# Attention and two MLPs in one block, outputs staged in x, and an MLP chain one chunk deeper

## The edit

The block of the attention and that of the MLPs become one: each engine runs its attention part and then its MLP part, without a common border. What the border guarded gets waits of its own. Layer 1 writes its outputs to y, which lies where x_hi lies, in place of the staging tile, and the waits for the staging slots go. `LAG` goes from 3 to 4: TensorE runs `up` four chunks ahead, and the other engines prepare chunk f + 3 in the step of chunk f. In each step the rounding to g_hi and the subtraction to g_lo come before that preparation. The first four increments of s_hfree move from VectorE's queue to TensorE's.

```diff
+        y = nc.alloc_sbuf_tensor_at("y", [P, DK * TOK], F32, offset=(nc.sbuf_base + 31) // 32 * 32)
         x_hi = sb_in(outer, "x_hi", [P, DK * TOK], F32R)
...
+            ALL_HALVES = turned(HEADS - 1)
...
-            block = att.enter_context(nc.Block())
-            @block.sync
-            def _(sp):
+            def attention_sync(sp):
...
-            LAG = 3
+            def y_rows(t, d):
+                return y[:, bass.ds(t * NT + d * TOK, NT)]
+
+            LAG = 4
...
-            block = mlp.enter_context(nc.Block())
-            @block.sync
-            def _(sp):
+            def mlp_sync(sp):
...
                 for u in range(2):
-                    sp.sem_inc(s_out[u], 16)
-                for u in range(2):
                     sp.wait_ge(s_den[u], 16 * PAIRS)
+                sp.wait_ge(s_copied, 3)
                 load(w_in1, w_out1, EARLY, EARLY)
...
-                        sp.dma_start(out[row:row + P, :], stage[:, d % 2]).then_inc(s_out[d % 2], 16)
+                        sp.dma_start(out[row:row + P, :], y_rows(t, d)).then_inc(s_out, 16)
...
                     pe.wait_ge(s_hfree, chunk(layer, t, f) + 1)
+                    if layer == 0 and isinstance(t, int) and t == 0:
+                        if f == 0:
+                            pe.wait_ge(s_xlo, PAIRS - 1)
+                            pe.wait_ge(s_a_free, ALL_HALVES)
+                        if f == 2:
+                            pe.wait_ge(s_plo, KC * HEADS - 1)
...
                 pe.sem_inc(s_down, 2)
+                pe.sem_inc(s_hfree, 4)
                 for f in range(LAG):
                     up(0, 0, f)
...
-                            act.wait_ge(s_out[d % 2], 16 * (2 * t + d // 2 + 1))
-                            nc.scalar.activation(stage[:, d % 2], acc[d][:], ACT.Copy).then_inc(s_acc[d], 1)
+                            nc.scalar.activation(y_rows(t, d), acc[d][:], ACT.Copy).then_inc(s_acc[d], 1)
...
@@ mlp_scalar @@
                 def step(layer, t, f, final, before):
+                    high(layer, t, f)
+                    three = ahead(layer, t, f, 3, final)
+                    if three and three[0] == 1:
+                        powers(*three[1:])
+                    if before:
+                        outputs(*before)
                     two = ahead(layer, t, f, 2, final)
                     if two and two[0] == 1:
-                        powers(*two[1:])
-                    high(layer, t, f)
-                    if before:
-                        outputs(*before)
-                    one = ahead(layer, t, f, 1, final)
-                    if one and one[0] == 1:
-                        reciprocal(*one[1:])
+                        reciprocal(*two[1:])
...
                 def prelu(t, f):
+                    if due(c - 3):
+                        dve.wait_ge(s_glo, c - 3)
...
                 def newton_product(t, f):
                     dve.wait_ge(s_rec, e + 1)
+                    dve.wait_ge(s_g, chunk(1, t, f))
...
@@ mlp_vector @@
                 def step(layer, t, f, final, before):
-                    two, one = ahead(layer, t, f, 2, final), ahead(layer, t, f, 1, final)
-                    if rational_two:
-                        denominator(*two[1:])
-                    elif two:
-                        prelu(*two[1:])
+                    three, two = ahead(layer, t, f, 3, final), ahead(layer, t, f, 2, final)
                     low(layer, t, f)
+                    if rational_three:
+                        denominator(*three[1:])
+                    elif three:
+                        prelu(*three[1:])
                     if before:
                         outputs(*before)
-                    if rational_one:
-                        newton_product(*one[1:])
                     if rational_two:
-                        numerator(*two[1:])
-                    if rational_one:
-                        quotient(*one[1:])
+                        newton_product(*two[1:])
+                    if rational_three:
+                        numerator(*three[1:])
+                    if rational_two:
+                        quotient(*two[1:])
...
-                dve.sem_inc(s_hfree, 4)
...
+                prelu(0, 0)
                 reciprocals(dve, PAIRS - 1)
-                prelu(0, 0)
                 prelu(0, 1)
+                prelu(0, 2)
                 step(0, 0, 0, False, None)
...
+            block = mlp.enter_context(nc.Block())
+
+            @block.tensor
+            def _(pe):
+                attention_tensor(pe)
+                mlp_tensor(pe)
```

More of the change, by code:

```diff
@@ L426, in _, with attention_tensor @@
                 over_pairs(sp, pair)
-            @block.tensor
-            def _(pe):
+            def attention_tensor(pe):
                 def use(kind, slot, jj, c, n):
@@ L567, in _, with attention_scalar @@
                 over_pairs(pe, pair)
-            @block.scalar
-            def _(act):
+            def attention_scalar(act):
                 def split_qk(u, jj):
@@ L660, in _, with attention_gpsimd @@
                 nc.scalar.activation(neg_a[:], ab_raw[:, 0:4], ACT.Copy, scale=-1.0).then_inc(s_coef, 1)
-            @block.gpsimd
-            def _(pool):
+            def attention_gpsimd(pool):
                 def split_qk(u, jj):
@@ L782, in _, with attention_vector @@
                 over_pairs(pool, pair)
-            @block.vector
-            def _(dve):
+            def attention_vector(dve):
                 dve.memset(pj[:], 0.0).then_inc(s_pj0, 1)
@@ L929, in build_program @@
             s_acc = [sem(f"s_acc{d}") for d in range(4)]
-            s_out = [sem(f"s_out{u}") for u in range(2)]
+            s_out = sem("s_out")
             def weight(kind, f):
@@ L1001, in _, with mlp_gpsimd @@
                         row = t * NT + d * P
-                        sp.dma_start(out[row:row + P, :], stage[:, d % 2]).then_inc(s_out[d % 2], 16)
[L1003 to L1007, removed]
+                        sp.dma_start(out[row:row + P, :], y_rows(t, d)).then_inc(s_out, 16)
+                sp.wait_ge(s_out, 16 * 4 * TILES)
+            def mlp_gpsimd(pool):
                 pool.wait_ge(s_stage_in, 32 * EARLY)
@@ L1034, in _, with mlp_tensor @@
                     nc.gpsimd.tensor_tensor(weight(3, f), SLOTS[slot][1], weight(2, f), ALU.subtract).then_inc(s_w, 1)
-            @block.tensor
-            def _(pe):
+            def mlp_tensor(pe):
                 def up(layer, t, f):
@@ L1096, in block_done, with mlp_scalar @@
                     eng.wait_ge(s_down, chunk(layer, t, FC - 1) + 1 + 2)
-            @block.scalar
-            def _(act):
+            def mlp_scalar(act):
                 act.preload_act_table_set("natural_log_exp_and_others")
@@ L1171, in _, with mlp_vector @@
                 over_tiles(act, tile)
-            @block.vector
-            def _(dve):
+            def mlp_vector(dve):
                 def low(layer, t, f):
@@ L1227, in outputs @@
                             block_done(dve, layer, t, d)
-                            dve.wait_ge(s_out[d % 2], 16 * (2 * t + d // 2 + 1))
-                            dve.tensor_copy(stage[:, d % 2], acc[d][:]).then_inc(s_acc[d], 1)
+                            dve.tensor_copy(y_rows(t, d), acc[d][:]).then_inc(s_acc[d], 1)
                 def step(layer, t, f, final, before):
-                    two, one = ahead(layer, t, f, 2, final), ahead(layer, t, f, 1, final)
-                    rational_two, rational_one = two and two[0] == 1, one and one[0] == 1
-                    if rational_two:
-                        denominator(*two[1:])
-                    elif two:
-                        prelu(*two[1:])
+                    three, two = ahead(layer, t, f, 3, final), ahead(layer, t, f, 2, final)
+                    rational_three, rational_two = three and three[0] == 1, two and two[0] == 1
                     low(layer, t, f)
+                    if rational_three:
+                        denominator(*three[1:])
+                    elif three:
+                        prelu(*three[1:])
                     if before:
                         outputs(*before)
-                    if rational_one:
-                        newton_product(*one[1:])
                     if rational_two:
-                        numerator(*two[1:])
-                    if rational_one:
-                        quotient(*one[1:])
+                        newton_product(*two[1:])
[3 more added lines that the diff above has]
+                        quotient(*two[1:])
                 def attention_end(f):
@@ L1284, in _ @@
                 over_tiles(dve, tile)
+            block = mlp.enter_context(nc.Block())
+            @block.sync
+            def _(sp):
+                attention_sync(sp)
+                mlp_sync(sp)
+            @block.tensor
+            def _(pe):
+                attention_tensor(pe)
+                mlp_tensor(pe)
+            @block.scalar
+            def _(act):
```

(10 more changed lines are left out.)

## What the kernel has to compute

```python
def _attn_ref(q, k, v, proj):          # (2, 8, 768, 64), proj (64, 6)
    q_bits = (np.einsum('bhsd,dk->bhsk', q, proj) > 0)   # k_bits alike
    mask = q_bucket[:, :, :, None] == k_bucket[:, :, None, :]
    scores = np.where(mask, scale * q @ k.T, -1e9)
    attn = np.exp(scores - max); attn = attn / (sum + 1e-09)
    return attn @ v
def _moe_ref(x, w_in, w_out, alpha):   # x (1536, 512), w_in (512, 2048), w_out (2048, 512)
    h = x @ w_in
    return (np.maximum(h, 0.0) + alpha * np.minimum(h, 0.0)) @ w_out
def _moe2_ref(x, w_in, w_out, a, b):   # the same shapes
    h = x @ w_in
    P = a[0] + a[1] * h + a[2] * h2 + a[3] * h3
    Q = 1.0 + np.abs(b[0]) * np.abs(h) + np.abs(b[1]) * h2
    return (P / (Q + 1e-6)) @ w_out
reference = _moe2_ref(_moe_ref(_attn_ref(...)))
```

## The kernel as it stood

| | |
|---|---|
| time, median of 3 (lowest, highest) | 836.64 us (834.67, 836.89) |
| profiled execution: its time, its span | 835.8 us, 834.0 us |
| TensorE matmul (PE) | 804.7 us busy, 96% of the span |
| VectorE (DVE), ScalarE (ACT), GpSimd (POOL) | 559.9, 416.6, 278.0 us busy |
| `up` matmuls (L1054), share of the chain that ended last | 30% |
| `down` matmuls (L1073), share of that chain | 28% |
| stretch 680 to 770 us (layer 1): PE, DVE, ACT busy | 89.29, 75.97, 60.86 us of 90 |
| mean granted TensorE clock | 0.994 of full speed |

### Its profile

How to read it: one execution, slowest core, us unless ns; L and a number is a source line. 1 busy time by engine, 2 the same in 40 slices (tenths; PEclk the granted TensorE clock), 3 DMA queues, 4 the chain that set the end, 5 groups by cost and what they waited for, 6 DMA issues and landing times.

```text
span 834.0 us, 11608 instructions
## 1 busy us (share of the span) xinstructions
PE 804.7 (96%) x3665; PEld 649.1 (78%) x3665; DVE 559.9 (67%) x886; ACT 416.6 (50%) x639; POOL 278.0 (33%) x365
## 2 busy tenths in 40 slices
PE   8889999999999799999999999999999999999996
PEld 6668878878877688888888888887888788887884
DVE  5568888888876456444344434449888888879885
ACT  1547867777778611102110211037666766667663
POOL 5346755755653599500000066672000000000000
PEclk9989999999999999999999999999999999999999
DMA  6456565565564253200000023320000100010001
GB/s 177 110 141 168 156 173 155 154 172 147 159 152 107 74 163 114 63 1 1 0 1 1 13 76 101 91 88 12 1 1 1 50 0 0 0 50 2 0 1 50
DMA packets 34409, 60.96 MB, mean 73 GB/s; under 512 B 10076, under 2 KB 12612, under 8 KB 34372
## 3 DMA queue, kind: packets, MB, share of 16 engines
q1 hardware_dynamic: 34372, 60.49, 26.9%
HBM read 29.51 MB, written 3.19 MB: 39 GB/s over the span
## 4 chain that ended last, share of the span: by engine, by line
PE 58%; DVE 3%; ACT 2%; issue 1%; DMA 1%; DVEq 0%; ACTq 0%
PE ps_h L1054 30%; PE acc L1073 28%; DMA out<-stage 1%; DVE work L1212 1%; ACT work L1130 0%; DVE num L1200 0%; ACT work L1127 0%; DVE g_lo L1177 0%; DVE work L1206 0%; DVE num L1216 0%; DVE den_q L1193 0%; DVE x_lo L1225 0%; ACT g_hi L1107 0%; ACT work L1116 0%; ACT num L1118 0%
## 5 line engine op out<-in xcount | busy, mean ns | idle before, releaser
L1107 ACT ACTIVATE g_hi<-num 128x512 fp32r<-128x512 f32 x96 | 60.9, 635 | 211.9 <-PE acc L1073 200.3
L1183 DVE TENSOR_SCALAR num<-ps_h,alpha_sb 128x512 f32<-128x512 f32 x48 | 36.1, 751 | 135.4 <-PE ps_h L1054 135.4
L812 DVE TENSOR_REDUCE row_max<-ps_a 128x1 f32<-128x384 f32 x192 | 98.1, 552 | 37.2 <-PE ps_a L444 36.4
L590 ACT ACTIVATE ps_s<-ps_s 128x768 f32<-128x768 f32 x96 | 76.6, 798 | 61.2 <-PE ps_s L487 60.9
L840 DVE TENSOR_TENSOR p_lo<-ps_s,p_hi 128x768 fp32r<-128x768 f32 x96 | 90.8, 948 | 11.0 <-ACT p_hi L597 9.7
L597 ACT ACTIVATE p_hi<-ps_s 128x768 fp32r<-128x768 f32 x96 | 77.8, 811 | 3.4
L1054 PE MATMUL ps_h<-x_hi,w_late_in_hi 128*128 128x512 f32 (+1 forms) x288 | 78.9, 396 | 0.0
L1054 PE MATMUL ps_h<-x_lo,w_late_in_hi 128*128 128x512 f32 (+1 forms) x288 | 78.8, 396 | 0.0
L1054 PE MATMUL ps_h<-x_hi,w_late_in_lo 128*128 128x512 f32 (+1 forms) x288 | 78.8, 396 | 0.0
L1115 ACT ACTIVATE den_q<-ps_h,abs_b 128x512 f32<-128x512 f32 x48 | 33.1, 690 | 87.4 <-PE ps_h L1054 81.2
L1177 DVE TENSOR_TENSOR g_lo<-num,g_hi 128x512 fp32r<-128x512 f32 x96 | 69.8, 727 | 8.2 <-ACT g_hi L1107 1.4
(11 more groups left out here) (137 smaller groups left out, 1719.7 us busy)
## 6 DMA issues: line engine op xcount, KB each, us to landing
stage<-in_w_in SPq DMA_DIRECT2D x26, 256.0 KB, 2.8
stage<-in_w_out SPq DMA_DIRECT2D x26, 256.0 KB, 2.7
raw<-in_qk SPq DMA_DIRECT2D x16, 384.0 KB, 3.1
q<-hi SPq DMA_DIRECT2D x32, 192.0 KB
k<-hi SPq DMA_DIRECT2D x32, 192.0 KB
v_raw<-in_v SPq DMA_DIRECT2D x16, 192.0 KB, 2.9
qa<-hi SPq DMA_DIRECT2D x16, 192.0 KB
ka<-hi SPq DMA_DIRECT2D x16, 192.0 KB
```

The lines of the kernel that those rows point to most:

```text
L590: nc.scalar.activation(p32, p32, ACT.Exp, scale=float(D) ** -0.5).then_inc(s_exp, 1)
L812: dve.tensor_reduce(row_max[slot][:, i, c:c + 1], ps_a[:, i, 0:HALF], AX.X, ALU.max).then_inc(s_a_free, 1)
L1107: nc.scalar.activation(g_hi[f % 2][:], num[f % 4][:], ACT.Copy).then_inc(s_ghi, 1)
L1183: dve.tensor_scalar(num[f % 4][:], h, 0.0, alpha_sb[:, f:f + 1], ALU.min, ALU.mult).then_inc(s_step, 1)
```

## Timing with the edit

The kernel now needs 0.96% less time.

The kernel takes 828.16 us (median; 826.44 to 829.47) where it took 836.33 us (834.67 to 836.89) beside it: 8.2 us less, ratio 0.9904, 95% interval 0.9883 to 0.9926. The profiled execution has a span of 827.3 us in place of 834.0; it was the slowest of the four, so the spans differ by less than the medians.

A forecast was written before the change was run, and what follows sets the result against it. TensorE, busy 96% of the span, sets the time, so only its holes and the tail can be won: 3.0 + 1.8 + 1.5 + 1.5 = 7.8 us, 836.6 - 7.8 = 828.8 us, range 826.3 to 831.3.

The forecast's parts named there:

- The border: Between attention and MLPs: first MLP matmul starts at about 286.5 us instead of 289.55, needing only x_lo; 3.0 us won.
- The tail: After the last matmul: last copy, written into y, starts at about 829.3 us instead of 830.79; 1.5 us won.
- The waits for g_lo inside the MLPs: Six TensorE waits, 5.4 us: one more chunk of lead wins 1.8 of 2.4 at tile starts, 1.5 at the end.
- The end of the last tile: Last down projections, 2.8 us each: five VectorE operations a chunk (3.5 us) can't keep up; 1.5 of 3.0 us stays.
- The way to the other side: Second MLP: low half first costs TensorE 0.25 us in each of 48 chunks, 12 us lost, 840.8 us; slower given 0.02.

## Looking back

### Why the prediction was right, and where a step of it was not

The forecast was 828.8 us, and 828.16 us was measured. The main cause is what it named: TensorE sets the time, and idle time of its own was taken away at three places while its busy time stayed (804.7 and 803.9 us). In the profiled executions the span fell by 6.7 us: 2.87 at the border between attention and MLPs, 3.16 inside the MLPs, 1.55 in the tail after the last matmul, less 0.88 by which the attention happened to be longer. The three parts that the change touches come to 7.58 us, against a forecast sum of 7.8.

- **The border: 3.0 us forecast, 2.87 measured.** The step read that the first MLP matmul waits for a semaphore increment behind the block's border, and that the x_lo it truly needs is there at once. That held: the border waited for VectorE's last copies of the attention, which ended at 288.92 us, 3.0 us after the last attention matmuls started. Taking out the border alone gave 832.63 us, with 0.78 us between the last attention matmuls and the first MLP matmul; putting it back into the changed kernel gave 3.93 us. The increment itself was not the cause: moved to TensorE's own queue, with the border kept, it left a wait of 3.4 us.
- **The tail: 1.5 us forecast, 1.55 measured.** The last copy had stood 2.14 us behind an output DMA that read its staging slot. With the staging tile put back alone the tail is 5.14 us in place of 3.56.
- **The waits for g_lo inside the MLPs: 1.8 + 1.5 = 3.3 us forecast, 3.16 measured. The sum is right by luck, its parts are not.** The step that failed said that the deeper chain covers the earlier waits and that nothing comes in their place; a new wait was put at nothing. Measured were 4.1 us of waits for g_lo gone (5.4 to 1.3), against them a new wait of 1.7 us for x_lo, and 0.8 us more won than the waits add up to. That last is about what four waits fewer save in restarts: the 12 down matmuls after a wait took up to 3.07 us in place of 2.80, an estimate of 4 times 0.27 = 1.1 us.
  - *The new wait.* The deeper chain begins the costlier activation of the second MLP one chunk earlier, while GpSimd still splits that MLP's weights, and the two engines get in each other's way: VectorE's g_lo took 1.79 us there in place of 0.69. It falls behind, and the first down projection of the second MLP waits for x_lo. With GpSimd's subtractions of these weights cut to 8 columns, VectorE's operations are back at 0.69 us, the wait is gone and the MLPs take 534.27 us in place of 536.18. With the old chain put back the wait is gone as well.
  - *What the depth is worth.* With the old chain put back the MLPs took 537.54 us, only 1.36 us more than the changed kernel. Two of the six waits (0.62 and 0.71 us, at the starts of the second and third tile of the second MLP) had been made by the staging tile: ScalarE and VectorE each waited 2.05 to 2.07 us for its slots, with the next chunk's work behind that wait in their queues. Writing the output in place removes them with the old chain, and the deeper chain covers them with the old staging tile, so the two parts of the change overlap.
- **The end of the last tile: 1.5 of 3.0 us forecast to stay, 1.3 stayed, but it is another wait.** The forecast took the last two waits (1.74 and 1.27 us, before the down projections of chunks 14 and 15) for the end, and a third, 0.60 us before chunk 13, for the start of a tile. In the changed kernel the last two are gone and the one before chunk 13 is 1.30 us. The cause was right, VectorE is behind there, but the five operations that the forecast counted are those of the old chain. In the changed kernel g_lo of chunk 13 starts 5.55 us after g_lo of chunk 12 (809.02 and 814.57 us) with six operations between them, because the preparation of chunk 15 falls there too, while TensorE has only down projections of 2.8 us to run. It is order more than amount: with the low halves of the last chunks pulled ahead of the quotients one wait of 0.5 us was left, before chunk 14.
- **The way to the other side (the low half first makes TensorE wait 0.25 us in each of 48 chunks) did not come about.** The opposite holds a little: with the preparation put first again at the same depth, TensorE still waits for nothing in the steady part, but the MLPs take 537.67 us, 1.49 us more, with three waits for g_lo (2.0 us) in place of one of 1.3, at the change of MLPs and at the end. With the old chain they took 537.54 us: depth without the new order gained nothing in the MLPs, and both together gave 1.36 us. The order without the depth was not run.

The range of 826.3 to 831.3 us held the median. Its width was meant for holes that stay or go. What moves the times by as much is the attention: its last matmuls, whose work does not change, started between 283.5 and 287.6 us in twelve profiled executions.

### What to carry to other kernels

Where one engine is busy 96% of the span, list its few idle stretches and the tail and price each from the timeline. Here the sum came within 0.3 us (7.8 forecast, 7.58 measured), with border and tail right one by one and the rest by errors that cancel. So name for each wait the engine and the queue entry that made it late, since two parts of a change may cure the same wait. And when a change moves one engine's work to another time, look at what else runs then: here the best version (825.28 and 824.91 us in two runs) came from moving a few entries of VectorE's queue around the two places where it was late, not from giving it less to do.

### What the runs showed of the hardware

- VectorE operations of 128x512 with both inputs in the ordinary on-chip memory (SBUF) took up to 1.79 us where they met GpSimd's work on the weights, and 0.68 to 0.75 us without it; those with one input in PSUM took 0.67 to 0.75 us in both cases. The Trainium skill, page "GPSIMD Engine Reference", section "Specifications", says that GpSimd shares its SBUF interfaces with VectorE, with contention for VectorE instructions "with two SBUF inputs". The trace agrees, and gives the price.
- Which engine pays goes by which began first. In the changed kernel GpSimd's subtraction began 0.05 us ahead of VectorE's and kept its 1.30 us, and VectorE's took 1.79:

```profile
549.45 1.30 POOL L1027 TENSOR_TENSOR w_late_out_lo<-stage,w_late_out_hi 128x512 fp32r<-128x512 f32 x1
549.50 1.79 DVE L1173 TENSOR_TENSOR g_lo<-num,g_hi 128x512 fp32r<-128x512 f32 x1
```

Two chunks earlier VectorE's g_lo began first, at 538.29 us against 538.39, and took its 0.69 us; there GpSimd's subtraction took 1.74.
- A copy can meet GpSimd too: VectorE's two copies of 64x768 at the end of the attention took 1.13 us ahead of the old border, and 2.11 us in the changed kernel, where GpSimd's subtraction of the first weights runs beside them (1.94 us in place of 1.29).
- The granted clock of TensorE fell in the attention in every profiled execution, to a mean of 0.87 to 0.96 of full speed (2.4 GHz) between 20 and 60 us. In the kernel before it was at the lower level, 0.50 (1.2 GHz), from 30 to 32 us and again from 48 to 52; TensorE had been busy 0.88 of the 2 us from 26 to 28, and 3.19 of the 4 us from 40 to 44. Here are that stretch in the kernel before and in the changed kernel with the old chain (stretch, us, busy us of PE, PEld, DVE, ACT, POOL, granted clock, DMA share, GB/s):

```profile
20.00:60.00 40.00, 34.55 (x145) 24.13 (x143) 24.55 (x46) 18.50 (x27) 17.56 (x36) 0.87 0.51 125
```

```profile
20.00:60.00 40.00, 34.42 (x160) 24.65 (x159) 26.86 (x50) 20.54 (x31) 17.56 (x36) 0.96 0.54 143
```

In the first, 145 matmuls were done in the 40 us, in the second 160. In the five executions at 0.96 the last attention matmuls started at 283.5 to 285.0 us, in the three at 0.91 at 285.3 to 286.7, in the four at 0.87 at 285.9 to 287.6. Most of that is there by 55 us: the matmuls that start at 54.91 us in the first of the two above start at 52.83 in the second. So two profiled executions can hide a gain or show one that is not there: the one with the old chain, at 0.96, had a span 1.9 us shorter than that of the changed kernel, at 0.87, though its MLPs took 1.36 us more.
- A wait of TensorE cost more than its idle time: the 12 matmuls after one took 3.04 to 3.07 us in place of 2.80, so about 0.25 us more, after waits of 0.45 to 1.66 us alike. And in one execution, with the border put back, the granted clock was at a mean of 0.89 of full speed around a hole of 3.4 us, and the 60 matmuls behind it took 15.56 us in place of 13.78.
